# A fifth row buffer, h of two tiles moved by SyncE, and separate buffers for the last tiles of a fused attention, MLP and routed-expert kernel

## The edit

`EARLY_X` goes from 4 to 5: rows of tile 4 are fetched to a buffer of their own, `xg4`, with a semaphore of their own, and `xg` takes tile 5. SyncE writes and reads back h of tile 2 (between its loads of expert chunks 2 and 3) and h of the last tile; GpSimd keeps the others. y of the tile before last goes to PSUM bank 6 and to `h_sb`, with `idx_aside` and `gate_aside`, and its scatter has a semaphore of its own. VectorE turns the second half of h behind the split of x. GpSimd's round begins with the column number and the write of h. Tile 2's round is outside the loops of ScalarE, VectorE and GpSimd, and one transpose of tile 3 comes three matmuls earlier.

```diff
 FIRST_TILES = 4
-EARLY_X = 4
+EARLY_X = 5
 ROWS_IN = 5 * 16
...
         idx_s, gate_s = sb("idx_s", [P, 1], U32), sb("gate_s", [P, 1])
+        idx_aside, gate_aside = sb("idx_aside", [P, 1], U32), sb("gate_aside", [P, 1])
         tok, first_e, leap = sb("tok", [P, 1]), sb("first_e", [P, 5]), sb("leap", [P, E])
...
             h2_lo = sb("h2_lo", [P, EKT, P], F32R, ph)
+        with ExitStack() as ph:
+            sb("below_xg4", [P, 4 * KT * TB + 12 * TB], F32, ph)
+            xg4 = sb("xg4", [P, XW], F32, ph)
         with ExitStack() as ph:
...
         h_go, load_go = sem("h_go"), sem("load_go")
+        h_aside_out, h_aside_in = sem("h_aside_out"), sem("h_aside_in")
+        row4_in, aside_copied, aside_stored = sem("row4_in"), sem("aside_copied"), sem("aside_stored")
         last_y, idx_s_copied, y_stored, rows_go = sem("last_y"), sem("idx_s_copied"), sem("y_stored"), sem("rows_go")
...
-            return load_sched(eng, R_CNT, 4 + n, NSUB - n, TILES - n)
+            return load_sched(eng, R_CNT, 9 + n, NSUB - n, TILES - n)
...
-            if isinstance(t, int):
+            if isinstance(t, int) and t < 4:
                 return PS[:, x_halves(t)[c], 2 * c * P:2 * (c + 1) * P]
...
+
+        def read_h(eng, t, landed):
+
+            parts = h_dram[t:t + 1] if isinstance(t, int) else h_dram[bass.ds(t, 1)]
+            for j in range(4):
+                eng.dma_start(h_t[32 * j:32 * j + 32].rearrange("a i c k b -> a i (c k b)"),
+                              parts[:, :, 256 * j:256 * (j + 1)].rearrange("o (i a) n -> (o a) i n", a=32)).then_inc(landed, 16)
...
                 sp.dma_start(e_chunk(c), w_exp[bass.ds(e, 1), c].rearrange("o p n -> (o p) n")).then_inc(eraw_in[c], 16)
+                if c == 2:
+                    sp.wait_ge(h_turned, 2)
+                    sp.dma_start(h_dram[2], h_sb[:]).then_inc(h_aside_out, 16)
+                    sp.wait_ge(h_aside_out, 16)
+                    read_h(sp, 2, h_aside_in)
             with sp.If(experts > 2):
...
                         sp.dma_start(e_chunk(c), w_exp[bass.ds(e, 1), c].rearrange("o p n -> (o p) n")).then_inc(eraw_in[c], 16)
+            last_tile, before_last = tiles_less(sp, 1), tiles_less(sp, 2)
+            sp.wait_ge(h_turned, before_last * 2)
+            sp.dma_start(h_dram[bass.ds(last_tile, 1)].rearrange("o p n -> (o p) n"), h_sb[:]).then_inc(h_aside_out, 16)
+            sp.wait_ge(h_lo_done, upto(h_lo_done, last_tile * 2))
+            sp.sem_inc(h_go, 1)
+            sp.wait_ge(h_aside_out, 32)
+            read_h(sp, last_tile, h_aside_in)
...
                 hi, lo = h_tiles(t, aside)
+                bank = 6 if aside else y_bank(t)
                 for ft in fts:
                     for k, (hp, wp) in enumerate(((hi, 0), (hi, 1), (lo, 0))):
-                        last = pe.matmul(PS[:, y_bank(t), :], hp[:, ft, :], w_half(off, KT + ft // 2, wp, ft % 2),
+                        last = pe.matmul(PS[:, bank, :], hp[:, ft, :], w_half(off, KT + ft // 2, wp, ft % 2),
                                          start=ft == 0 and k == 0, stop=ft == EKT - 1 and k == 2, skip_group_check=True)
...
             half_product(0, 0, range(6, 12)).then_inc(half_done, 1)
-            half_product(0, 1, range(0, 6))
+            half_product(0, 1, range(0, 3))
             transpose_x(3)
-            half_product(0, 1, range(6, 12)).then_inc(w1e_done, 1)
+            half_product(0, 1, range(3, 12)).then_inc(w1e_done, 1)
             second_product(1, 0, range(6, 7))
...
-            def finish_tile(t, aside=False):
+            def finish_tile(t, finished=None, aside=False):
...
                 order, off = load_sched(pe, R_ORD, t, 1, E), load_sched(pe, R_OFF, t, 0, WCH)
-                pe.wait_ge(y_done, upto(y_done, t))
+                if not aside:
+                    pe.wait_ge(y_done, upto(y_done, t if finished is None else finished))
                 pe.wait_ge(e_lo_done, upto(e_lo_done, order * WCH))
...
                 finish_tile(t)
-            finish_tile(before_last, True)
-            finish_tile(last_tile)
+            finish_tile(before_last, aside=True)
+            finish_tile(last_tile, before_last)
...
                 if not early_tile(t):
-                    act.wait_ge(h_in, landed if landed is not None else t * 64 - 64)
+                    if landed is None:
+                        act.wait_ge(h_in, t * 64 - 128)
+                    else:
+                        act.wait_ge(*landed)
                     for i in range(4):
...
                 act.wait_ge(w2e_done, upto(w2e_done, t))
-                upper_h(t)
+                upper_h(t, (h_aside_in, 64) if isinstance(t, int) else None)
                 finish(t - 1)
...
-                upper_h(t, landed, True)
+                upper_h(t, (h_in, fourth_last * 64), True)
                 finish(third_last)
...
             act.wait_ge(sched_ready, 1)
-            third_last, before_last, last_tile = (tiles_less(act, n) for n in (3, 2, 1))
-            landed, last_landed = third_last * 64, before_last * 64
-            with act.Fori(2, before_last) as t:
+            halves(2)
+            fourth_last, third_last, before_last, last_tile = (tiles_less(act, n) for n in (4, 3, 2, 1))
+            with act.Fori(3, before_last) as t:
                 split_and(t, halves)
             split_and(before_last, halves_aside)
-            upper_h(last_tile, last_landed)
-            finish(before_last)
+            upper_h(last_tile, (h_aside_in, 128))
+            act.wait_ge(w2e_done, upto(w2e_done, last_tile))
+            act.wait_ge(aside_copied, 2)
+            act.activation(h_sb[:, 0:DM], PS[:, 6, :], ACT.Copy, scale=gate_aside[:]).then_inc(y_done, 1)
             act.wait_ge(w2e_done, upto(w2e_done, last_tile + 1))
-            act.wait_ge(idx_s_copied, last_tile + 1)
+            act.wait_ge(idx_s_copied, last_tile)
             act.activation(y_sb[:], PS[:, 5, :], ACT.Copy, scale=gate_s[:]).then_inc(last_y, 1)
...
                 dve.wait_ge(xg_lo_done, t * 2)
-                dve.wait_ge(rows_in, t * ROWS_IN - (EARLY_X - 1) * ROWS_IN)
+                if isinstance(t, int):
+                    dve.wait_ge(row4_in, ROWS_IN)
+                else:
+                    dve.wait_ge(rows_in, t * ROWS_IN - (EARLY_X - 1) * ROWS_IN)
+                rows = xg4 if isinstance(t, int) else xg
                 dve.transpose(xt[:].rearrange("p k (i b) -> p i k b", i=4),
-                              xg[:, 0:DM].rearrange("p (i a k) -> p i k a", i=4, k=KT)).then_inc(tx_done, 2)
+                              rows[:, 0:DM].rearrange("p (i a k) -> p i k a", i=4, k=KT)).then_inc(tx_done, 2)
...
-            def turn_h(t, written=None):
+            def turn_h(t, written=None, halves=range(2)):
...
                 parts = h_sb[:].rearrange("p (j c n) -> p j c n", j=4, c=2)
-                if not isinstance(t, int) or t > 2:
-                    dve.wait_ge(h_out, t * 16 - 32 if written is None else written)
-                for c in range(2):
+                for c in halves:
                     if c == 0:
+                        if isinstance(t, int) and t == 3:
+                            dve.wait_ge(h_aside_out, 16)
+                        if not isinstance(t, int):
+                            dve.wait_ge(h_out, t * 16 - 48 if written is None else written)
                         dve.wait_ge(half_done, t - 1)
...
             chain.ran(dve.tensor_copy(sched[:, R_CNT, 0:1], cum[:, E - 1:E]))
-            chain.ran(dve.tensor_scalar(sched[:, R_CNT, 5:8], iota[:, 1:4], -1.0, cum[:, E - 1:E], ALU.mult, ALU.add))
+            chain.ran(dve.tensor_scalar(sched[:, R_CNT, 10:15], iota[:, 1:6], -1.0, cum[:, E - 1:E], ALU.mult, ALU.add))
             chain.ran(dve.tensor_copy(sched[:, R_CNT, 1:2], ocum[:, E - 1:E]))
...
                 turn_x(t + 2)
-                turn_h(t + 1)
+                turn_h(t + 1, halves=(0,))
                 lower_x(t + 2)
+                turn_h(t + 1, halves=(1,))
                 lower_h(t)
...
+            turns(2)
             before_last, last_tile = tiles_less(dve, 2), tiles_less(dve, 1)
-            written = tiles_less(dve, 3) * 16
-            with dve.Fori(2, before_last) as t:
+            written = tiles_less(dve, 4) * 16
+            with dve.Fori(3, before_last) as t:
                 split_and(t, turns)
...
-            def keep_meta(t):
-
-                if isinstance(t, int):
+            def keep_meta(t, landed=None):
+
+                if isinstance(t, int) and t < 4:
                     pool.wait_ge(gathered, t * 16 + 16)
+                elif isinstance(t, int):
+                    pool.wait_ge(row4_in, ROWS_IN)
                 else:
-                    pool.wait_ge(rows_in, t * ROWS_IN - (EARLY_X - 1) * ROWS_IN)
-                pool.tensor_copy(meta_of(t, slice(0, 2)), xg[:, DM:XW]).then_inc(meta_copied, 1)
```

(128 more changed lines are left out.)

## The program it belongs to

```python
N, D, E, F = (3072, 512, 8, 1024)
logits = x @ w_gate
expert_idx = np.argmax(logits, axis=1)
...
gate_w = probs[np.arange(N), expert_idx]
for e in range(E):
    mask = expert_idx == e
    xe = x[mask]
    h = np.maximum(xe @ w1[e], 0.0)
    ye = h @ w2[e]
    out[mask] = gate_w[mask, None] * ye
```

## Where the time went without the edit

| what | before |
|---|---|
| median of three runs | 983.6 us |
| profiled execution, its own time | 985.23 us |
| span of the profiled execution | 983.6 us |
| TensorE matmul busy | 949.9 us (97%) |
| VectorE busy | 653.0 us (66%) |
| ScalarE busy | 583.6 us (59%) |
| GpSimd busy | 532.5 us (54%) |
| mean granted TensorE clock | 0.992 |

### One profiled run, no edit

One profiled execution on the slowest core, in us unless ns is written; L12 is line 12 of the kernel. 1 busy time (PEld: TensorE's weight loads), 2 busy tenths in 40 slices (PEclk: granted clock), 3 DMA queues, 4 the chain that ended last, 5 costly groups with the idle time before them and its releaser, 6 DMA issues.

```text
span 983.6 us, 19557 instructions
## 1 busy us (share of the span) xinstructions
PE 949.9 (97%) x5728; PEld 768.6 (78%) x5729; DVE 653.0 (66%) x1138; ACT 583.6 (59%) x1300; POOL 532.5 (54%) x642
## 2 busy tenths in 40 slices
PE   7999999999999999999999999999799899999995
PEld 4777777888888888788888878887588787788883
DVE  4787788867876786687769777864554735647330
ACT  5998778776676676667667767851333423325221
POOL 2796455444554455446444645643467557566662
PEclk8999999999999999999999999999999999999999
DMA  8999713940692098019301021203787765864451
GB/s 285 366 399 367 253 43 118 366 161 1 231 359 95 0 325 275 0 69 351 93 0 32 32 97 43 67 31 123 226 259 217 219 199 155 258 193 129 134 171 47
DMA packets 68432, 166.98 MB, mean 170 GB/s; under 512 B 8599, under 2 KB 14359, under 8 KB 68384
## 3 DMA queue, kind: packets, MB, share of 16 engines
q1 hardware_dynamic: 51120, 119.06, 35.7%
q0 software_dynamic: 16960, 47.26, 15.3%
q10 hardware_dynamic: 304, 0.04, 0.0%
HBM read 81.69 MB, written 85.43 MB: 170 GB/s over the span
## 4 chain that ended last, share of the span: by engine, by line
PE 66%; issue 11%; DMA 9%; DVE 4%; ACT 4%; POOL 3%; POOLq 2%; DVEq 0%; ACTq 0%
PE PS L710 25%; PE PS L550 25%; PE PS L584 4%; DMA h_t<-h_by_quadrant 3%; PE PS L593 2%; DMA pad_rows<-rows_by_expert 2%; PE PS L654 2%; PE PS L643 2%; PE PS L626 2%; DMA out<-y_sb,idx_s 2%; DMA qk<-qk_all 1%; DVE h_sb L1243 1%; PE PS L763 1%; POOL h_t L1661 1%; DVE weights L1349 1%
## 5 line engine op out<-in xcount | busy, mean ns | idle before, releaser
L550 PE MATMUL PS<-xs,weights 128*128 (+1 forms) x1152 | 280.8, 392 | 0.0
L1576 POOL TENSOR_TENSOR g_lo<-g_sb,g_hi 128x512 fp32r<-128x512 f32 x96 | 125.0, 1302 | 263.7 <-ACT g_hi L1014 263.7
L550 PEld LDWEIGHTS PS<-xs,weights 128*128 128x128 f32 x1152 | 213.6, 188 | 44.0
L710 PE MATMUL PS<-weights,g_hi 128*128 128x512 f32 x768 | 238.0, 391 | 1.5 <-POOL g_lo L1576 1.0
L710 PEld LDWEIGHTS PS<-weights,g_hi 128*128 128x128 f32 x768 | 143.1, 188 | 35.3 <-issue 3.2
L710 PE MATMUL PS<-weights,g_lo 128*128 128x512 f32 x384 | 149.5, 389 | 0.0
L584 PE MATMUL PS<-weights,xg_hi 128*128 (+1 forms) x432 | 136.0, 396 | 8.8 <-DVE xg_lo L1205 8.8
L995 ACT ACTIVATE b_ln<-PS,cf 128x512 f32<-128x512 f32 x96 | 66.0, 688 | 130.5 <-PE PS L550 130.2
L593 PE MATMUL PS<-weights,h_hi 128*128 (+1 forms) x432 | 133.7, 391 | 5.1 <-ACT y_sb L961 2.5
L1579 POOL TENSOR_TENSOR den<-den,b_r 128x512 f32<-128x512 f32 x96 | 128.1, 1334 | 3.7 <-ACT b_r L1022 3.4
L1268 DVE SCALAR_TENSOR_TENSOR den<-den,b_r 128x512 f32<-128x512 f32 x96 | 66.0, 688 | 76.4 <-POOL den L1579 76.3
(11 more groups left out here) (221 smaller groups left out, 1509.3 us busy)
## 6 DMA issues: line engine op xcount, KB each, us to landing
rows_by_expert<-pad_rows SPq DMA_DIRECT2D x16, 1799.0 KB, 20.5
e_raw<-w_exp SPq DMA_DIRECT2D x34, 512.0 KB, 4.1
qk<-qk_all SPq DMA_DIRECT2D x32, 420.0 KB, 6.0
h_by_quadrant<-h_sb POOLq DMA_DIRECT2D x25, 512.0 KB
h_t<-h_by_quadrant POOLq DMA_DIRECT2D x100, 128.0 KB, 3.3
rows_by_expert<-pad_rows SPq DMA_DIRECT2D x8, 1542.0 KB, 21.4
vw<-v_all SPq DMA_DIRECT2D x32, 384.0 KB, 5.8
rows_by_expert<-pad_rows SPq DMA_DIRECT2D x8, 1285.0 KB, 19.1
```

The source lines that it names most:

```text
L550: last = pe.matmul(PS[:, H_BANK + f % 2, :], w[:, wp], rhs, start=k == 0, stop=k == 3 * KT - 1)
L710: last = pe.matmul(PS[:, ACC_BANK + s, :], gp[:, f % 2, s * P:(s + 1) * P], w[:, wp], start=f == 0 and k == 0, stop=f == FT - 1 and k == 2)
L1576: pool.tensor_tensor(g_lo[:, q], g_sb[:], g_hi[:, q].bitcast(F32), ALU.subtract).then_inc(g_lo_done, 1)
```

## On the chip

Change in run time: +1.1%.

The changed kernel takes 994.5 us (991.28 to 996.86) against 983.0 us of the kernel before on the same chips: the ratio is 1.0109, with a 95% interval of 1.0060 to 1.0158. It is slower by 1.1%; 975.0 us had been forecast.

A forecast was written before the change was run, and what follows sets the result against it. TensorE was taken to bound the stage; gains of 4.7 us at the start, 1 in the loop and 2.3 at the end sum to 8 us, with a little more from the last h: 975.0 us, range 969.5 to 981.5.

The forecast's parts named there:

- The sum: Whole kernel: 4.7 us at the start, 1 in the loop and 2.3 at the end, together 8 us won.
- The step on the order of h's turn: In the tile loop: half of h's turning behind the split of x readies x about 0.6 us sooner; 1 us won.
- the strongest way to the other side: Tile loop: h's later second half makes TensorE wait some 0.6 us in 22 rounds, 13 us; over 1% slower: 0.05.
- The start: Start of the tile loop: SyncE's read of h of tile 2 some 3 us earlier; 4 to 5 us won.
- The 1 us that the prediction hoped for from the clock: Start of the tile loop: a shorter gap may keep TensorE's clock up, 1 us more within the 4 to 5.
- The end: Last tiles: own bank, own token list and SyncE's earlier read shorten waits of 1.16 and 1.30 us; 2.3 us won.
- The tail: Behind the last GpSimd scatter, from 975.15 to 983.6 us: claimed to stay, no gain.

## Afterwards

### Why the prediction was wrong

The changed kernel takes 994.5 us against 983.0; 975 had been forecast. The main cause of the slower time is none of the parts that the change is about: its two new one-column buffers stand ahead of almost all others and move them by 64 bytes against the weights, and at that distance the matmuls with the weights start later, each after the one before it. In 200 us of the MLP stage, which the change doesn't touch, 913 matmuls start where 931 did, with TensorE busy throughout at full clock; the median distance between two of them goes from 227 to 233 ns, and the stage from 563.6 to 573.2 us. The kernel before with 64 unused bytes at that place takes 996.6 us against 983.5, ratio 1.0135, about 13 us; the changed kernel with its two buffers placed so that nothing moves takes 981.6, and with the weights moved up by the same 64 bytes 983.8.

- **The sum had no term for the place of the buffers.** It counted waits of TensorE and took its pace as given. The diff shows the two buffers; nothing in the profile of before said that their place matters, and only runs did. The missing term is +13 us, larger than the whole gain.
- **The step on the order of h's turn had the wrong sign.** The prediction gave the loop 1 us of gain for having x ready 0.6 us sooner, and named as the strongest way to the other side that h's second half is turned later and the whole round slips, for 13 us. That mechanism is what happened, at half the size in the changed kernel: with the old order put back, on top of unmoved buffers, it takes 974.8 us instead of 981.6. The new order alone makes the kernel before 991.7 us, 11 us more. GpSimd's write of h comes 3.8 us behind the turn of x instead of 3.1, the next rows are fetched behind it, and the quickest round of the changed kernel's loop takes 10.1 us instead of 9.3. TensorE needs 10.9 us for its matmuls of a round, so it does not wait 0.6 us in each round, as the prediction's rival had it; it waits in a few, behind the split of an expert's weights, since the loop then catches up by less per round. The step that failed was to ask only when TensorE's input is ready, and not what stands behind the delayed instruction in the queue of GpSimd.
- **The start gained nothing that can be told from noise.** 4 to 5 us were forecast, from a read of h of tile 2 some 3 us earlier. SyncE issues that read 5.8 to 6.4 us behind the first matmul of tile 3's product, GpSimd did so after 5.3, so the read is not earlier. h is there sooner all the same, split from 10.0 us behind that matmul instead of 13.0 in the traces before and after, and TensorE's wait of 2.44 us for it is gone; over all traces it is 10.0 to 12.0 us in the kernels that have the change's start unaltered and 11.6 to 13.0 with the old one. But from the first matmul of tile 3's product to that of tile 5 it takes 22.5 us in the changed kernel with nothing moved, where it took 23.7, and traces of the unchanged code have 22.3 to 23.7. Loop bounds loaded behind tile 2's round hold ScalarE for 2.2 us, the wait for x of tile 5 grows from 2.7 to 4.0 us, and once these loads are moved ahead, the weights are late, since SyncE spends 7.4 us on h between two of their chunks. With the loads ahead and one chunk issued before the wait for h the kernel takes 972.9 us. The 1 us that the prediction hoped for from the clock did not come: the granted clock from 700 to 720 us is 0.91 before, 0.92 after, and 0.83 in the changed kernel with nothing moved.
- **The end was right in kind.** 2.3 us were forecast for the two last waits of 1.16 and 1.30 us. They fell to 0.17 and 0.49 us in the changed kernel, 1.8 us less. With unmoved buffers they are 1.30 and 0.43 us with the new order of the turn, and with the old order one of 0.50 us is left.
- **The tail was wrong to our benefit.** It was forecast to stay; from the last scatter to the end it fell from 8.45 to 3.3 us, 3.2 us of that by GpSimd's drain ahead of the last tiles, which leaves the closing one 0.3 us (6.5 us without it). Counted from TensorE's last matmul, which holds the scatter too, 4.7 us are won.

So the forecast of 975 us meets the time of the change with nothing moved and with the old order of the turn, 974.8 us, by luck. By the traces of that kernel and of the one before, the time from tile 3's first product to the end is 6.2 us shorter: 4.7 us behind the last matmul, which had been forecast at nothing, 1.9 us in the last three products, and -0.4 us for the start and the loop together, which had been forecast at 5.7. The clock is not the cause of the loss either: the matmuls start later at a granted clock of 1.00.

The Trainium skill, "SBUF — State Buffer", section "Who interferes with whom", gives TensorE two read ports, one for the moving operand and one for LDWEIGHTS, and calls them independent. Taken at its word, that would make the distance between the two operands in memory cost nothing; the runs here differ, 930 matmuls against 914 in 200 us by moving the weights by 64 bytes with or without the rest. The measurement decides: a distance between the weights and the buffers behind them has a price. Whether it arises at these ports no run shows.

### What to carry to other kernels

When a kernel is bound by back-to-back matmuls, a new small buffer is a change of its own: compare the addresses of the matmul operands before and after, count the matmuls in a stretch that the change doesn't touch, and put new buffers behind the operands, or pad so that the distances change by a multiple of 256 bytes, which cost nothing in the two cases tried here. Before delaying an instruction by a fraction of a microsecond to have another sooner, follow what the in-order queue behind it does next: in a ring of engines the longer way round is paid in every round that has to catch up. A drain of GpSimd ahead of the end took 3 us off the closing one here, by the trace; on the device time (981.6 us with it, 983.6 without) that is not clear of noise. And before calling a gain of 1 us in one stretch a gain, look at that stretch in several traces of unchanged code: the start of this loop varies by 1.4 us by itself.

### What the hardware showed that had not been expected

- The pace of fp32r matmuls with 512 columns depends on the distance in SBUF between the weights and the other buffers: in the MLP stage they start 227 ns apart at the old distance and 233 ns apart with 64 bytes more (the median of each), at the same granted clock of 1.00. The mean of a weight load stayed at 188 ns.
- Distances changed by +32, +64, +128 and -64 bytes are slow (908 to 914 matmuls in 200 us, where it is 931), changed by -256 and -512 fast (932 and 931), and moving both sides together by 64 bytes is fast (930).
- GpSimd's closing drain takes 5.1 us behind the scatters of the kernel before, 0.3 us if a drain was made some 20 us earlier, and 3.4 us in the same kernel without that.
